# A router chain on the vector engine with other links: 16-bit membership, counts between ranks, one-hot rows tile by tile

## The diff under test

Membership is written as 16-bit numbers at once, with no 32-bit copy, and the skip rule is applied by pushing `best` out of reach for skipped tokens. The sums per partition follow the membership. PE multiplies them for the counts in the middle of the rank matmuls, with semaphores of its own. Rounding up to 128 is a mask of bits in place of a shift, and the bases come from the scan directly. The one-hot rows are made by 18 instructions of 128 columns, each against one scalar per partition, in place of 3 of 768 columns against a broadcast. The tile bounds, and with them `routed`, come after the one-hot rows; `active` is made later.

```diff
--- before.py
+++ after.py
@@ -170,21 +170,19 @@
         mark = sb("mark", [P, T_TILES, E], F32)
         best = sb("best", [P, T_TILES], F32)
         active = sb("active", [P, T_TILES], F32)
-        member = sb("member", [P, T_TILES, E + 1], F32)
         member_b = sb("member_b", [P, T_TILES, E + 1], BF16)
         excess = sb("excess", [P, T_TILES, E], F32)
         total = sb("total", [P, T_TILES], F32)
         per_part = sb("per_part", [P, E + 1], F32)
         per_part_b = sb("per_part_b", [P, E + 1], BF16)
         count_i = sb("count_i", [P, E], I32)
-        tiles_f = sb("tiles_f", [P, E], F32)
-        hi_f = sb("hi_f", [P, E], F32)
         place = sb("place", [P, T_TILES, E + 1], F32)
         slot_f = sb("slot_f", [P, T_TILES], F32)
         from_f = sb("from_f", [P, T_TILES], F32)
         token_f = sb("token_f", [P, SLOT_TILES], F32)
         tile_tokens = sb("tile_tokens", [P, 1], U32)
         row_i = sb("row_i", [P, T_TILES], U32)
+        row_f = sb("row_f", [P, T_TILES], F32)
         slot_tile_i = sb("slot_tile_i", [P, T_TILES], U32)
         counting = sb("counting", [P, P], BF16)
         ids = sb("ids", [P, T_TILES, 2], BF16)
@@ -238,6 +236,8 @@
         exp_ready = sem("exp_ready")
         exp_done = sem("exp_done")
         member_ready = sem("member_ready")
+        parts_counted = sem("parts_counted")
+        counts_done = sem("counts_done")
         ranks_done = sem("ranks_done")
         routed = sem("routed")
         back_ready = sem("back_ready")
@@ -886,10 +886,13 @@
             n_all = T_TILES * (E + 1)
             pe.matmul(RANKS[:, 0:n_all], before[:], flat, start=True, stop=False)
             for z in range(1, T_TILES):
-                pe.matmul(RANKS[:, z * (E + 1):n_all], ones_b[:], flat[:, 0:n_all - z * (E + 1)],
-                          start=False, stop=z == T_TILES - 1)
-
-            pe.matmul(COUNTS, ones_b[:], per_part_b[:], start=True, stop=True).then_inc(ranks_done, 1)
+                if z == T_TILES // 2:
+                    pe.wait_ge(parts_counted, 1)
+                    pe.matmul(COUNTS, ones_b[:], per_part_b[:], start=True, stop=True).then_inc(counts_done, 1)
+                last = pe.matmul(RANKS[:, z * (E + 1):n_all], ones_b[:], flat[:, 0:n_all - z * (E + 1)],
+                                 start=False, stop=z == T_TILES - 1)
+            last.then_inc(ranks_done, 1)
+
             def numbers(part, lo, hi):
                 for t in range(lo, hi):
                     last = pe.matmul(NUMBERS[part], at_row[:, t, :], id_at_tile[part][:, t].rearrange("p a g -> p (a g)"),
@@ -1348,40 +1351,35 @@
             dve.wait_ge(logits_tails, 1)
             choice = logits[:, :, 0:E]
             step(dve.reduce_max(top[:], choice, AX.X))
-            top_b = top[:].unsqueeze(2).to_broadcast(all_e)
-            dve.tensor_tensor(excess[:], choice, top_b, ALU.subtract).then_inc(exp_ready, 1)
-
-            step(dve.tensor_tensor(mark[:], choice, top_b, ALU.is_equal))
-            step(dve.tensor_tensor(mark[:], mark[:], prefer[:].unsqueeze(1).to_broadcast(all_e), ALU.mult))
+            step(dve.tensor_tensor(excess[:], choice, top[:].unsqueeze(2).to_broadcast(all_e), ALU.subtract))
+            dve.sem_inc(exp_ready, 1)
+
+            step(dve.scalar_tensor_tensor(mark[:], excess[:], 0.0, prefer[:].unsqueeze(1).to_broadcast(all_e), ALU.is_equal, ALU.mult))
+            dve.tensor_scalar(member_b[:, :, E], logits[:, :, E], 0.0, None, ALU.is_le)
             step(dve.reduce_max(best[:], mark[:], AX.X))
-            step(dve.tensor_tensor(mark[:], mark[:], best[:].unsqueeze(2).to_broadcast(all_e), ALU.is_equal))
-            step(dve.tensor_scalar(active[:], logits[:, :, E], 0.0, None, ALU.is_gt))
-            step(dve.tensor_tensor(member[:, :, 0:E], mark[:], active[:].unsqueeze(2).to_broadcast(all_e), ALU.mult))
-            step(dve.tensor_scalar(member[:, :, E], active[:], -1.0, 1.0, ALU.mult, ALU.add))
-            step(dve.reduce_sum(per_part[:], member[:].rearrange("p t e -> p e t"), AX.X))
-            step(dve.tensor_copy(per_part_b[:], per_part[:]))
-            dve.tensor_copy(member_b[:], member[:]).then_inc(member_ready, 1)
+            step(dve.scalar_tensor_tensor(best[:], member_b[:, :, E], -2.0 * E, best[:], ALU.mult, ALU.add))
+            dve.tensor_tensor(member_b[:, :, 0:E], mark[:], best[:].unsqueeze(2).to_broadcast(all_e), ALU.is_equal
+                              ).then_inc(member_ready, 1)
+            dve.wait_ge(member_ready, 1)
+            step(dve.reduce_sum(per_part[:], member_b[:].rearrange("p t e -> p e t"), AX.X))
+            dve.tensor_copy(per_part_b[:], per_part[:]).then_inc(parts_counted, 1)
             x_out(PAIRS - 1)
             x_tail_out(PAIRS - 1)
 
             dve.wait_ge(counting_ready, 1)
-            step(dve.tensor_scalar(ids[:, :, 0], counting[:, 0:T_TILES], float(P), None, ALU.mult))
+            dve.tensor_scalar(ids[:, :, 0], counting[:, 0:T_TILES], float(P), None, ALU.mult)
+            dve.wait_ge(counts_done, 1)
+
+            step(dve.tensor_scalar(count_i[:], COUNTS[:, 0:E], 1.0, P - 1.0, ALU.max, ALU.add))
+            step(dve.tensor_scalar(count_i[:], count_i[:], -P, None, ALU.bitwise_and))
+            step(dve.tensor_tensor_scan(base_f[:, 1:], count_i[:], zeros_e[:], 0.0, ALU.add, ALU.add))
+
+            all_g = [P, T_TILES, E + 1]
             dve.wait_ge(ranks_done, 1)
-            step(dve.tensor_scalar(count_i[:], COUNTS[:, 0:E], P - 1.0, None, ALU.add))
-            step(dve.tensor_scalar(count_i[:], count_i[:], P.bit_length() - 1, None, ALU.arith_shift_right))
-            step(dve.tensor_scalar(tiles_f[:], count_i[:], 1.0, None, ALU.max))
-            step(dve.tensor_tensor_scan(hi_f[:], tiles_f[:], zeros_e[:], 0.0, ALU.add, ALU.add))
-            step(dve.tensor_copy(tile_hi[:], hi_f[0:1, :]))
-            step(dve.tensor_tensor(tile_lo[:], hi_f[0:1, :], tiles_f[0:1, :], ALU.subtract))
-            step(dve.tensor_scalar(base_f[:, 1:], hi_f[:], float(P), None, ALU.mult))
-
-            all_g = [P, T_TILES, E + 1]
             step(dve.tensor_tensor(place[:], RANKS[:, 0:T_TILES * (E + 1)].rearrange("p (t e) -> p t e", e=E + 1),
                                    base_f[:].unsqueeze(1).to_broadcast(all_g), ALU.add))
-            step(dve.tensor_tensor(place[:], place[:], member[:], ALU.mult))
+            step(dve.tensor_tensor(place[:], place[:], member_b[:], ALU.mult))
             step(dve.reduce_sum(slot_f[:], place[:], AX.X))
-            step(dve.tensor_copy(slot_i[:], slot_f[:]))
-            dve.sem_inc(routed, 1)
 
             def ids_by_tile(part, lo, hi):
                 all_s = [P, T_TILES, hi - lo]
@@ -1396,13 +1394,18 @@
                 step(dve.reduce_sum(token_f[:, lo:hi], NUMBERS[part].rearrange("p (a g) -> p g a", a=2), AX.X))
                 dve.tensor_copy(token_i[:, lo:hi], token_f[:, lo:hi]).then_inc(token_ready, 1)
 
+            step(dve.tensor_copy(slot_i[:], slot_f[:]))
             step(dve.tensor_scalar(row_i[:], slot_i[:], P - 1, None, ALU.bitwise_and))
+            dve.tensor_copy(row_f[:], row_i[:])
             step(dve.tensor_scalar(slot_tile_i[:], slot_i[:], P.bit_length() - 1, None, ALU.logical_shift_right))
-            step(ids_by_tile(0, 0, FIRST))
+            ids_by_tile(0, 0, FIRST)
             for lo, hi in PIECES:
-                part = [P, hi - lo, P]
-                dve.tensor_tensor(at_row[:, lo:hi], counting[:].unsqueeze(1).to_broadcast(part),
-                                  row_i[:, lo:hi].unsqueeze(2).to_broadcast(part), ALU.is_equal).then_inc(picks_ready, 1)
+                for t in range(lo, hi):
+                    last = dve.tensor_scalar(at_row[:, t], counting[:], row_f[:, t:t + 1], None, ALU.is_equal)
+                last.then_inc(picks_ready, 1)
+            dve.tensor_scalar(tile_lo[:], base_f[0:1, 0:E], 1.0 / P, None, ALU.mult)
+            step(dve.tensor_scalar(tile_hi[:], base_f[0:1, 1:], 1.0 / P, None, ALU.mult))
+            dve.sem_inc(routed, 1)
 
             tokens(0, 0, FIRST)
 
@@ -1410,6 +1413,7 @@
             step(dve.reduce_sum(total[:], excess[:], AX.X))
             step(dve.tensor_scalar(total[:], total[:], 1e-9, None, ALU.add))
             step(dve.reciprocal(total[:], total[:]))
+            step(dve.tensor_scalar(active[:], member_b[:, :, E], -1.0, 1.0, ALU.mult, ALU.add))
             step(dve.tensor_tensor(gate[:], total[:], active[:], ALU.mult))
 
             step(dve.tensor_scalar(from_f[:], slot_f[:], -float(SKIPPED), None, ALU.add))
```

## The computation

```python
x = attention(q, k, v)                       # [2304, 512]
do_compute = x @ w_skip > 0                  # other tokens pass unchanged
xc = x[do_compute]
logits = xc @ w_gate                         # [n, 8]
e_idx = np.argmax(logits, axis=1)            # the first of equal maxima
probs = softmax(logits)
gate_w = probs[np.arange(len(xc)), e_idx]
for e in range(8):
    mask = e_idx == e
    h = np.maximum(xc[mask] @ w1[e], 0.0)    # 512 -> 1024
    y[mask] = gate_w[mask, None] * (h @ w2[e])
out[do_compute] = xc + y
h = out @ w_in                               # 512 -> 2048
g = np.maximum(h, 0.0) + alpha * np.minimum(h, 0.0)
return g @ w_out
```

## Baseline

| | |
|---|---|
| time, median of 3 runs | 864.86 us (863.51 to 865.21) |
| the profiled execution: its own time, its span | 866.72 us, 864.9 us |
| mean granted PE clock | 0.972 |
| PE busy | 808.3 us (93%) |
| DVE busy | 459.7 us (53%) |
| ACT busy | 256.8 us (30%) |
| POOL busy | 258.1 us (30%) |
| chain that ended last, by engine | PE 80%, SPq 6%, DVE 5%, issue 3%, DMA 3%, POOL 2%, ACT 1% |

### One profiled run, no edit

The page is one execution under the profiler, slowest core; times in us unless marked ns, Lnnn a source line. Parts: engine busy times, 40 slices in busy tenths (PEclk is TensorE's granted clock), DMA queues, the critical chain, the costliest instruction groups (busy, mean ns, idle before and its releaser), DMA issues.

```text
span 864.9 us, 15180 instructions
## 1 busy us (share of the span) xinstructions
PE 808.3 (93%) x5137; PEld 704.2 (81%) x5138; DVE 459.7 (53%) x921; ACT 256.8 (30%) x621; POOL 258.1 (30%) x191
## 2 busy tenths in 40 slices
PE   6999989999649999999769999999999999999997
PEld 4677767777548999989669889989988998998996
DVE  4688778888763434235644634444444534444442
ACT  5465555655333323133311121111112112112111
POOL 7768667684011142014278810000001001000000
PEclk9999999999859999999969999999999999999999
DMA  7899999876417676159333110001002002001001
GB/s 161 195 211 246 231 239 245 223 187 187 113 48 264 244 245 230 36 179 330 139 105 110 49 60 13 0 9 64 0 0 73 0 0 73 0 0 37 1 1 37
DMA packets 94602, 99.16 MB, mean 115 GB/s; under 512 B 64112, under 2 KB 65264, under 8 KB 94064
## 3 DMA queue, kind: packets, MB, share of 16 engines
q1 hardware_dynamic: 85920, 70.89, 30.4%
q0 software_dynamic: 4208, 14.95, 6.0%
q10 hardware_dynamic: 4448, 13.01, 4.1%
HBM read 64.78 MB, written 20.19 MB: 98 GB/s over the span
## 4 chain that ended last, share of the span: by engine, by line
PE 80%; SPq 6%; DVE 5%; issue 3%; DMA 3%; POOL 2%; ACT 1%; DVEq 0%; POOLq 0%
PE bank L977 23%; PE bank L988 22%; PE bank L927 11%; PE bank L941 8%; PE bank L805 3%; PE bank L816 3%; PE bank L793 2%; PE bank L840 2%; PE bank L786 2%; SPq L427 1%; SPq L424 1%; PE bank L759 1%; DVE neg_max L1208 1%; DMA qk_t<-qk_t 1%; POOL qk_t L628 1%
## 5 line engine op out<-in xcount | busy, mean ns | idle before, releaser
L1506 DVE TENSOR_SCALAR g_sb<-bank,alpha_sb 128x384 f32<-128x384 f32 x96 | 59.3, 618 | 218.7 <-PE bank L977 218.6
L1168 ACT CAST g_hi<-g_sb 128x384 fp32r<-128x384 f32 x96 | 49.4, 514 | 322.1 <-DVE g_sb L1508 322.1
L977 PE MATMUL bank<-u_hi,wi_hi 128*128 128x384 f32 x384 | 130.5, 340 | 1.4 <-DVE u_lo L1479 1.4
L977 PE MATMUL bank<-u_hi,wi_lo 128*128 128x384 f32 x384 | 130.5, 340 | 0.0
L977 PE MATMUL bank<-u_lo,wi_hi 128*128 128x384 f32 x384 | 130.0, 339 | 0.0
L988 PE MATMUL bank<-wo_lo,g_hi 128*128 128x512 f32 x285 | 112.6, 395 | 0.0
L988 PE MATMUL bank<-wo_hi,g_hi 128*128 128x512 f32 x285 | 111.6, 392 | 0.8 <-DVE g_lo L1512 0.8
L988 PE MATMUL bank<-wo_hi,g_lo 128*128 128x512 f32 x285 | 112.3, 394 | 0.0
L1056 ACT ACTIVATE p_sb<-bank,neg_max 128x128 f32<-128x128 f32 (+2 forms) x144 | 79.4, 552 | 76.9 <-DVE neg_max L1208 73.5
L927 PEld LDWEIGHTS bank<-rows_t,w_sb 128*128 128x128 f32 x832 | 97.3, 196 | 2.6 <-DVE rows_t L1423 1.5
L927 PE MATMUL bank<-rows_t,w_sb 128*128 128x128 f32 x832 | 97.5, 279 | 1.1 <-DVE rows_t L1423 1.1
(11 more groups left out here) (178 smaller groups left out, 1222.2 us busy)
## 6 DMA issues: line engine op xcount, KB each, us to landing
w_sb<-in_moe_w_dram ACTq DMA_DIRECT2D x6, 2048.0 KB, 7.8
w_sb<-in_moe_w_dram SPq DMA_DIRECT2D x6, 2048.0 KB, 10.0
qk_t<-qk_t SPq DMA_DIRECT2D x30, 288.0 KB, 4.0
w_sb<-in_moe_w_dram SPq DMA_DIRECT2D x16, 512.0 KB, 5.9
qk_t<-qk_t SPq DMA_DIRECT2D x34, 144.0 KB, 2.5
v_nat<-in_v_dram SPq DMA_DIRECT2D x32, 128.0 KB, 3.1
y_out<-in_moe_w_out_dram POOLq DMA_DIRECT2D x16, 256.0 KB, 3.0
out_dram<-y_out SPq DMA_DIRECT2D x16, 256.0 KB, 2.7
```

What stands on the lines that cost most here:

```text
L977: last = pe.matmul(dst, w[:, j, P * f:P * f + P], u[:, j, :], start=z == 0, stop=z == len(terms) - 1)
L1506: dve.tensor_scalar(g, a, 0.0, alpha_sb[:, f:f + 1], ALU.min, ALU.mult).then_inc(neg_done, 1)
```

## A guess before measuring

The router's chain on DVE, overlapped by nothing, was taken as the bound: rows starting about 2.7 us earlier plus 0.4 us saved in them make 3.1 us. Predicted 861.8 us, range 860.2 to 863.9.

## Measured

The edit hardly moved the run time (-0.24%).

| | before | changed |
|---|---|---|
| time, median (lowest to highest) of 20 runs each | 866.18 us (863.51 to 867.85) | 863.84 us (861.61 to 866.22) |
| ratio to before, 95% interval | | 0.9976 (0.9968 to 0.9984) |
| span of the profiled execution | 864.9 us | 863.2 us |
| mean granted PE clock | 0.972 | 0.973 |
| DVE busy | 459.7 us | 459.4 us |

The change makes the kernel 0.24% faster, 2.3 us between the medians. The kernel before has a higher median in 20 runs (866.18 us) than in the 3 runs that were known before the prediction (864.86 us).

What follows compares the result with a forecast made beforehand.

Steps and rivals of the forecast that it cites:

- The membership: DVE links up to the 16-bit membership: about 3.3 us before, 1.7 us in the new chain, so 1.6 us saved.
- The counts: Count links on DVE: idle 0.74 us before them goes, moved sums (about 0.65) use most; seven links become three, 0.8 less.
- the vanished idle time of 0.74 us: Idle time in front of the counts: it goes because the counts are multiplied amid the ranks.
- The one-hot rows: Eighteen instructions instead of three on DVE: 2.1 to 2.7 us against 2.70 us, taken as 0.4 us saved.
- The forecast's way to a slower kernel: Eighteen row instructions without overlap, 0.31 us each, 5.6 us; clock back 1.5 us late: 866.4 us; chance of slower 0.05.
- the fixed part: Issue cost of each one-hot row instruction on DVE: about 0.08 us of the 0.23 us between two of 144 columns.
- The return of TensorE's clock: Clock back 4 to 6 us after expert matmuls begin: should move along, more or less, worth about 1 us either way.

## Afterwards

### Why the prediction was right in its mechanism and off in its size

**The main cause.** The kernel is 0.24% faster because the chain from the router's first link to the first token numbers, which nothing overlaps, went from 12.52 to 10.19 us. That is 2.33 us, and the medians fell by 2.34 us (866.18 to 863.84). An agreement this close is luck, since the interval of the ratio allows 1.4 to 2.8 us. That the chain is passed on whole is shown apart from it: with instructions added that made the chain 12.2 us longer, the end came 12.3 us later behind the first link, and with 2.1 us of links added the first expert matmul came 2.08 us later.

**The membership: right.** 1.6 us were forecast for the links up to the 16-bit membership and 1.55 measured. With this part alone in the kernel before, the token numbers came 1.53 us nearer and the ratio was 0.9985 (0.9971 to 0.9998).

**The counts: right in sum, wrong in one reason.** The forecast let the one-hot rows begin 2.7 us earlier in all, and they begin 2.66 us earlier. Its priced parts make 2.5 of this; about 0.2 it left without a price to the signal that was moved behind the rows, and between the slots and the rows 0.15 us was saved. But it ascribed the vanished idle time of 0.74 us to the counts being multiplied amid the ranks. With that matmul put back behind all ranks, the first count link started 3.63 us behind the first link, where the changed kernel has 3.62. PE's clock was higher in that trace (0.76 over the rank matmuls, against 0.50); at 0.50 the place is worth about 0.1 us, by an estimate from the traces. The idle time went because the sums per partition now come behind the membership and run beside the rank matmuls. The other 0.8 us come from the shorter chain of count links.

**The one-hot rows: the step that failed.** The forecast took 0.4 us saved; they cost 0.3 us more, 3.01 against 2.70 us. With the old rows put back into the changed kernel the token numbers came 0.28 us nearer, and with the new rows alone in the kernel before they came 0.27 us later. The forecast was right that these instructions run at two to four times one column per ns: in groups of eight, 96 columns more cost 0.024 us each, which is four per ns. The forecast's way to a slower kernel, one column per ns and no overlap, is out with it. The Trainium skill, "VectorE: DVE Perf Modes", section "The perf-mode tier table", gives this kind of instruction four elements per cycle on 16-bit data in SBUF; by that and the clock of 0.96 GHz in the same page's section "Specifications", an estimate for 96 columns is 0.025 us, and the trace agrees. What was mis-sized is the fixed part. The forecast took 0.08 us from two neighbouring instructions that read tensors only. Measured with groups of eight such instructions are 0.07 us for an instruction with its scalar built in, and 0.06 us more when the scalar is read per partition: 0.162 us from start to start, with 0.03 for the columns. The scalar read per partition is what the forecast had no term for. Eighteen times the unforeseen 0.05 us is 0.9 us, most of the distance between the 2.1 us at the fast rate and the 3.0 measured. The Trainium skill, "VectorE: DVE Perf Modes", section "The TRN2 errata — SBUF-src ops pay a fixed extra latency per instruction", says that many small tiles pay a fixed latency each that a large one pays once; these runs agree, with 0.07 us for each of the 18 besides the scalar.

**The sum.** Up to the rows 2.7 us was forecast and 2.66 measured. Then 0.3 was lost in place of 0.4 won, which makes 2.3 us instead of 3.1.

**The time itself.** 861.8 us was forecast and 863.84 measured, 2.0 us more and just inside the range, which went to 863.9. About 0.7 us of that is the rows. The other 1.3 us, the larger part, is the baseline: the forecast subtracted from 864.86 us, the median of 3 runs, and 20 runs of the same kernel have 866.18. The profiled execution had taken 866.72 us and stood outside the range of those 3 runs, a sign that was there to be seen.

**The clock.** The return of TensorE's clock was forecast to move along with the chain, within 1 us either way, and in the mean it did (9.25 us for the first tile's 64 matmuls against 9.46). In the changed kernel's three traces the first tile's 64 matmuls took 9.51, 9.44 and 8.80 us, in two of the kernel before 9.88 and 9.03, and in the other kernels of the study up to 10.31. They start while the granted clock is at 0.50 (1.2 GHz), and it is back at 1.00 (2.4 GHz) 3 to 6 us later; the traces of one kernel differ by 0.7 and 0.85 us. These traces show scatter of this size, and no gain of the change.

**What stays open.** In two of three traces of the changed kernel one load of an expert's second weights took 12.0 or 13.0 us and cost TensorE 0.6 to 1.0 us; in the third none did, nor in nine traces of other kernels with the load in one piece. With each load issued in two halves, rounding began 2 us or more earlier after the issue, but the second half was rounded no earlier and the kernel got no faster (ratio 0.9984, 0.9968 to 1.0000). Whether the changed kernel meets such loads more often, and what brings them, isn't settled. With 2.1 us of links added to the chain the medians moved by only 1.0 us; that is within the intervals of the ratios, but it does not confirm the whole 2.1 us by itself.

### What to carry to other kernels

Before splitting a wide vector instruction into many narrow ones that run at a faster rate per column, price the fixed part with the operand form that is really used: here 0.13 us for a comparison with a scalar read per partition, against 0.07 us with the scalar built in, so that 18 of 128 columns (3.01 us) lose to 3 of 768 (2.70 us) although their columns run at four per ns. A short, unoverlapped chain can be judged from one trace, as distances from its own first link, long before the medians can; and a forecast in microseconds is no better than its baseline, which moved by 1.3 us from 3 runs to 20. When work is moved off the engine that carries such a chain, look at once for the next engine to wait for: scaling attention's last outputs on ScalarE took 0.94 us off DVE and gave 0.30, because DVE then waited 0.46 us for the counts from PE.

### What the runs showed of the hardware

- A 16-bit comparison of 128 columns on DVE follows the one before it after 0.162 us with a scalar per partition; eight of them take 1.39 us, and 0.91 us with the scalar built in.
- After a gap, the 64 matmuls of the first expert tile start at a granted clock of 0.50, and it is back at 1.00 anywhere from 3 to 6 us later; they take 8.80 to 10.31 us for the same work.
- A comparison of 768 columns against a broadcast takes 0.96 us whether the numbers that are spread are of 16 or of 32 bits.
- A semaphore step of its own between two links of a chain costs 0.10 us there.
- The same work ahead of the router ended between 230.06 and 233.80 us, a spread larger than the whole gain of this change.
